# Value product of a head in two bursts of three chunks, and the rounding of the keys dealt out anew between ScalarE, Pool and VectorE

## The chip, the cores and the metric

One core of a Trainium2 chip runs one program. The metric is device time in microseconds, and the number given for a kernel is the median of its runs. The engines are TensorE (PE, with its weight loads shown apart as PEld), VectorE (DVE), ScalarE (ACT), GpSimd (POOL) and SyncE (SP), which issues most transfers. Each runs its own list of instructions in order, and they meet at semaphores.

## What is computed

Attention over 16 heads (batch 2, 8 heads) of 768 positions and 64 dimensions, with a mask from hashes, and then two feed-forward layers over the result. All data is float32.

```python
q_bits = (np.einsum('bhsd,dk->bhsk', q, proj) > 0)      # 6 bits; k_bits likewise
mask = q_bucket[:, :, :, None] == k_bucket[:, :, None, :]
scores = np.where(mask, scale * q @ k.T, -1e9)
attn = softmax(scores);  out = attn @ v                 # per head, 768 x 768 weights
h = np.maximum(np.maximum(x @ w1, x @ w2), x @ w3);  x = h @ w_out
h = x @ w_in;  g = piecewise quadratic of h;  out = g @ w_out
```

## The kernel before

The program has two stages. The attention stage takes about the first 270 us of the profiled execution, the feed-forward layers take the rest, and the change touches only the first.

**Slots.** A head's 768 queries are six tiles of 128, and the stage is a row of slots, one per tile: slot 0 to slot 5 of head 0, then of head 1, and so on. Each engine has a function `slots` that lists its work slot by slot, and pairs of heads 2 to 6 run in a loop. The work of a tile is spread over later slots:

- Slot s of head h, on PE: scores of tile s (`score_unit`, four matmuls of 384 columns, L818 and L821) into one of two score buffers. So a score unit waits for the exponential of two slots earlier, which frees its buffer (`exp_done`).
- DVE then takes the row maximum (`maximum`, L667) and ACT the exponential with the row sum (`exponentials`, L484). Each third slot DVE makes the reciprocals of three row sums (`statistics`).
- Three slots later POOL multiplies the weights by the reciprocals (`normalise`, L374).
- Six slots later PE transposes the tile (`transpose_half`, six transposes of 128 columns, L790). The first three go to one PSUM bank that ACT copies out (`bring_first`, L474), the other three to another that DVE copies out (`bring_second`, L644). There is one bank of each kind, so the transposes of a slot wait for the two copies of the slot before (`copied_first`, `copied_second`).
- Twelve slots later PE multiplies one chunk of the transposed weights by the values (`attend`, L803): two matmuls, one for each half of the queries, each into its own 64 columns of the array. Each float32 matmul here is two instructions, so a chunk is four rows of the trace.
- Eighteen slots later, in slots 0 and 1, ACT copies the head's result out (`evict`, L497).

**Preparation of the next head.** Queries and keys are needed as a rounded part and a remainder. In slot 0 ACT rounds the next head's queries (`round_queries`, L461) and POOL scales and rounds its keys (`round_keys`, L356). In slot 1 POOL makes the queries' remainder (`cut_queries`, L362) and DVE the keys' (`cut_keys`, L626). In slot 3 PE multiplies both with the hash projection (`sum_bits`, eight matmuls, L775 to L778), which waits for both remainders (`q_low`, `k_low`), and DVE thresholds the sums (`take_bits`, L634); a transfer on SP's queue then moves some of the bits into place for the next head's scores.

On ACT, a slot is `bring_first`, `exponentials`, then in slot 0 the rounding, then in slots 0 and 1 the eviction. On DVE it is `maximum`, `statistics` (slots 0 and 3), `bring_second`, then in slot 1 `cut_keys` and in slot 3 `take_bits`. On PE it is the scores, the hash sums (slot 3), the transposes, the value product. These orders are written out by hand, and no engine passes over a waiting instruction of its own.

Heads 0 and 1 have no value product beside them, and head 0 has no transposes either. After head 15's scores there are six slots with transposes of head 15 and the value product of head 14, and then the value product of head 15 alone.

Of the kernel before, what the change touches and what calls it, by code (L numbers as in the profile page):

```python
# [25 lines left out]
ALU = mybir.AluOpType  # L26
ACT = mybir.ActivationFunctionType
AX = mybir.AxisListType
F32 = mybir.dt.float32
F32R = mybir.dt.float32r  # L30

P = 128
# [14 lines left out]
def program(nc, BITS, q_t, k_t, v_r, proj, w_up, w_mid, w_in, w_out, out):  # L47


    HEADS, D, S = q_t.shape[0], q_t.shape[1] // 2, q_t.shape[2]  # L50
    TILES = S // P
    HALF = S // 2
    GROUP = TILES // 2
    PAIRS = HEADS // 2
    SLOTS = 2 * TILES
# [29 lines left out]
    def sem(name):  # L85
        return keep(nc.semaphore(name))
# [116 lines left out]
    stats_parts = sem("stats_parts")  # L203
    stats_ready = sem("stats_ready")
    normalised = sem("normalised")
    transposed = sem("transposed")
    copied_first = sem("copied_first")
    copied_second = sem("copied_second")
# [121 lines left out]
    def _(pool):  # L330
        def gate(n):


            nc.gpsimd.tensor_tensor(gate_cell[0:1, n:n + 1], identity[0:1, 1:2], identity[0:1, 1:2], ALU.add)  # L334
# [13 lines left out]
        nc.gpsimd.affine_select(out=identity[:, :], in_=identity[:, :], compare_op=ALU.not_equal, fill=1.0,  # L348
                                base=0, pattern=[[-1, P]], channel_multiplier=1).then_inc(pool_consts, 1)

        def round_keys(pair, h, n, free):
            pool.wait_ge(k_loaded[n], 16 * pair + 16)
            if not free:
                pool.wait_ge(scores_ready, TILES * h - TILES)
            gate(3)
            nc.gpsimd.tensor_scalar(k_main[n][:, :], k_raw[n][:, :], SCALE, 1.0,  # L356
                                    ALU.mult, ALU.mult).then_inc(k_high, 1)

        def cut_queries(h, n):

            pool.wait_ge(q_high, h + 1)
            nc.gpsimd.tensor_tensor(q_main[n][0:D, :], q_raw[n][0:D, :], q_main[n][0:D, :].bitcast(F32),  # L362
                                    ALU.subtract).then_inc(q_low, 1)

        def normalise(pair, s, unguarded):

# [23 lines left out]
        def slots(pair, begun, last):  # L390
            for s in range(SLOTS):
                n, i = s // TILES, s % TILES
                h = 2 * pair + n
                more = not (last and n == 1)
                if i == 0 and more:
                    round_keys(pair + n, h + 1, 1 - n, begun == 0 and n == 0)
                if i == 1 and more:
                    cut_queries(h + 1, 1 - n)
                if begun or s >= LAG_NORM:
                    normalise(pair, s, not begun and s == LAG_NORM)  # L400
                if begun >= 2:
                    split_out(pair, s)
# [55 lines left out]
    def _(act):  # L458
        def high_of(out, in_):

            return nc.scalar.activation(out, in_, ACT.Copy)  # L461

        def round_queries(pair, n):
            act.wait_ge(q_loaded[n], 16 * pair + 16)
            high_of(q_main[n][:, :], q_raw[n][:, :]).then_inc(q_high, 1)

        def bring_first(pair, s, begun):

            u = s - LAG_T
            head, at = u // TILES, slice((u % TILES) * P, (u % TILES + 1) * P)  # L470
            act.wait_ge(transposed, 2 * SLOTS * pair + (2 * u + 1))
            if u % TILES == 0 and begun + head >= 2:
                act.wait_ge(attended, 2 * pair + (head - 1))
            nc.scalar.activation(pt[head % 2][:, 0:GROUP, at],  # L474
                                 transpose_bank(0).rearrange("p (c q) -> p c q", q=P),
                                 ACT.Copy).then_inc(copied_first, 1)

        def exponentials(pair, s, bringing):

            i = s % TILES  # L480
            act.wait_ge(max_ready, SLOTS * pair + (s + 1))
            if bringing:
                act.wait_ge(transposed, 2 * SLOTS * pair + (2 * (s - LAG_T) + 2))
            nc.scalar.activation(weights[:, i, :].rearrange("p (j k) -> p j k", j=2),  # L484
                                 bank[:, 2 * (i % 2):2 * (i % 2) + 2, 0:HALF], ACT.Exp,
                                 bias=minus_max[:, s:s + 1],
                                 accum_out=row_sum[:, s:s + 1]).then_inc(exp_done, 1)
# [12 lines left out]
        def slots(pair, begun, last):  # L500
            for s in range(SLOTS):
                n, i = s // TILES, s % TILES
                bringing = begun or s >= LAG_T
                if bringing:
                    bring_first(pair, s, 2 * begun)
                exponentials(pair, s, bringing)
                if i == 0 and not (last and n == 1):
                    round_queries(pair + n, 1 - n)
                if i < 2 and SLOTS * begun + s >= LAG_OUT:
                    evict(pair, s, begun)  # L510

# [5 lines left out]
        nc.scalar.activation(k_main[0][:, :], k_raw[0][:, :], ACT.Copy, scale=SCALE).then_inc(k_high, 1)  # L517
        act.wait_ge(q_high, 1)
        high_of(q_mask[0][D:P, :], q_main[0][D:P, :].bitcast(F32)).then_inc(high_moved[0], 16)
        slots(0, 0, False)  # L520
        slots(1, 1, False)
        with act.Fori(2, PAIRS - 1) as pair:
# [60 lines left out]
    def _(dve):  # L583
# [37 lines left out]
        nc.vector.tensor_tensor(q_main[0][0:D, :], q_raw[0][0:D, :], q_main[0][0:D, :].bitcast(F32),  # L621
                                ALU.subtract).then_inc(q_low, 1)

        def cut_keys(h, n):
            dve.wait_ge(k_high, h + 1)
            nc.vector.scalar_tensor_tensor(k_mask[n][D:P, :], k_raw[n][D:P, :], SCALE, k_main[n][D:P, :].bitcast(F32),  # L626
                                           ALU.mult, ALU.subtract).then_inc(k_low, 1)

        def take_bits(h, n):

            dve.wait_ge(bits_summed, h + 1)
# [38 lines left out]
        def slots(pair, begun, last):  # L670
            for s in range(SLOTS):
                n, i = s // TILES, s % TILES
                h = 2 * pair + n
                more = not (last and n == 1)
                maximum(pair, s)
                if s % GROUP == 0 and (begun or s):
                    statistics(pair, s)
                if begun or s >= LAG_T:
                    bring_second(pair, s, 2 * begun)
                if i == 1 and more:  # L680
                    cut_keys(h + 1, 1 - n)
                if i == HASH and more:
                    take_bits(h + 1, 1 - n)

        cut_keys(0, 0)
        dve.wait_ge(mask_zeros[0], 3)
        take_bits(0, 0)
        dve.wait_ge(first_bits_summed, 1)
        nc.vector.tensor_scalar(q_mask[0][D // 2:D, :].rearrange("p (j k) -> p j k", j=2),
# [73 lines left out]
    def _(pe):  # L763
# [29 lines left out]

        def attend(pair, s):

            head, c = s // TILES - LAG_PV // TILES, s % TILES
            n = head % 2
            if c == 0:
                pe.wait_ge(copied_first, SLOTS * pair + TILES * (head + 1))
                pe.wait_ge(copied_second, SLOTS * pair + TILES * (head + 1))  # L800
                pe.wait_ge(v_loaded[n], 16 * pair + (16 * (head // 2) + 16))
            for j in two:
                done = mm(bank[j * D:(j + 1) * D, 6 + n, 0:HALF], v_raw[n][:, c, :],  # L803
                          pt[n][:, c, j * HALF:(j + 1) * HALF], start=c == 0, stop=c == TILES - 1)
            if c == TILES - 1:
                done.then_inc(attended, 1)

        def score_unit(pair, h, n, i, t, free):
# [180 lines left out]
```

## Time and profile before

| What | Value |
|---|---|
| median of 3 runs | 753.27 us (752.59 to 754.41) |
| profiled execution, its own time | 753.02 us |
| its span, first to last instruction | 751.2 us |
| mean granted TensorE clock | 0.993 of full speed |
| busy: PE, PEld | 729.0 us (97%), 625.5 us (83%) |
| busy: DVE, POOL, ACT | 440.9 (59%), 393.4 (52%), 308.1 (41%) us |
| chain that ended last, shares | PE 77%, DVE 11%, ACT 6%, issue 4%, DMA 1% |

The profiled execution is 0.25 us under the median. Matmuls are pipelined, so PE counts as busy even where one could have started earlier; how long a piece of work holds PE is read from the start of one group of matmuls to the start of the next.

### The profile page before, as it was taken

How to read it: one execution, taken by the hardware profiler on the slowest of the kernel's cores; microseconds unless marked ns; L12 is line 12 of the kernel's file. 1: busy time of each engine (PE TensorE's matmuls, PEld its weight loads, DVE VectorE, ACT ScalarE, POOL GpSimd, SP SyncE). 2: the span in 40 equal slices, each digit the busy share in tenths (PEclk: the TensorE clock that was granted, in tenths of full speed). 3: DMA queues.
4: the chain of work that ended last, by engine and by line, in shares of the span. 5: the costliest groups of instructions: out<-in, count | busy, mean ns of one | idle time of the engine just before them, and what ended most of it. 6: DMA issues, size and time to landing. Idle time of an engine off the chain costs nothing.

```text
span 751.2 us, 12397 instructions
## 1 busy us (share of the span) xinstructions
PE 729.0 (97%) x3988; PEld 625.5 (83%) x3988; DVE 440.9 (59%) x690; ACT 308.1 (41%) x604; POOL 393.4 (52%) x457
## 2 busy tenths in 40 slices
PE   6799999999999999999999999989999999999997
PEld 5666677667766689999989899969999999999996
DVE  6888888888887535442255555562544225555554
ACT  3566666676666621111243434331111123434343
POOL 5666867768676645243564545460433355545441
PEclk8999999999999999999999999999999999999999
DMA  4223222232223021111122211313111122211212
GB/s 164 58 58 109 86 66 67 70 113 74 65 67 104 26 85 42 63 42 46 47 84 70 70 56 56 126 42 126 56 49 42 49 70 68 72 56 56 65 33 84
DMA packets 22458, 52.17 MB, mean 69 GB/s; under 512 B 2740, under 2 KB 4916, under 8 KB 22440
## 3 DMA queue, kind: packets, MB, share of 16 engines
q1 hardware_dynamic: 20712, 48.80, 21.2%
q10 hardware_dynamic: 1728, 3.15, 1.1%
q8 instruction: 9, 0.15, 0.1%
q14 instruction: 9, 0.07, 0.0%
HBM read 45.29 MB, written 3.15 MB: 64 GB/s over the span
## 4 chain that ended last, share of the span: by engine, by line
PE 77%; DVE 11%; ACT 6%; issue 4%; DMA 1%; DVEq 0%; SPq 0%; ACTq 0%
PE bank L862 15%; PE bank L864 15%; PE bank L863 15%; PE bank L803 10%; PE bank L790 8%; PE bank L818 7%; DVE work_c L746 6%; PE bank L821 4%; DVE work_a L743 3%; ACT work_a L563 2%; ACT g_high L461 2%; ACT work_b L561 1%; PE bank L775 1%; PE bank L778 1%; PE bank L776 1%
## 5 line engine op out<-in xcount | busy, mean ns | idle before, releaser
L334 POOL TENSOR_TENSOR gate_cell<-identity 1x1 f32<-1x1 f32 x137 | 26.3, 192 | 328.7 <-PE bank L864 251.2
L746 DVE TENSOR_TENSOR work_c<-work_a,work_b 128x384 f32<-128x384 f32 x64 | 82.2, 1285 | 73.8 <-ACT work_a L563 73.8
L667 DVE TENSOR_REDUCE minus_max<-bank 128x1 f32<-128x768 f32 x96 | 91.7, 956 | 35.0 <-PE bank L821 32.7
L374 POOL TENSOR_SCALAR weights<-weights,row_inv,row_uniform 128x768 f32<-128x768 f32 x96 | 104.6, 1094 | 0.0
L484 ACT ACTIVATE weights<-bank,minus_max 128x768 f32<-128x768 f32 x96 | 86.4, 900 | 41.1 <-DVE minus_max L667 41.1
L424 POOL TENSOR_TENSOR ring_low<-ring_raw,ring_high 128x512 fp32r<-128x512 f32 (+2 forms) x52 | 99.6, 1915 | 4.3
L862 PE MATMUL bank<-x_high,ring_high 128*128 x288 | 96.7, 336 | 0.0
L863 PE MATMUL bank<-x_low,ring_high 128*128 x288 | 96.6, 335 | 0.0
L864 PE MATMUL bank<-x_high,ring_low 128*128 x288 | 96.5, 335 | 0.0
L862 PE MATMUL bank<-y_high,ring_high 128*128 128x384 f32 x256 | 86.9, 339 | 1.6 <-ACT work_b L561 1.6
L864 PE MATMUL bank<-y_high,ring_low 128*128 128x384 f32 x256 | 86.8, 339 | 0.0
L863 PE MATMUL bank<-y_low,ring_high 128*128 128x384 f32 x256 | 86.7, 339 | 0.0
L803 PE MATMUL bank<-pt,v_raw 128*64 128x384 f32 x384 | 81.9, 510 | 0.0
L790 PE MATMUL bank<-identity,weights 128*128 128x128 f32 x576 | 79.4, 273 | 1.7 <-DVE pt L644 1.6
L862 PE MATMUL bank<-out_high,g_high 128*128 128x512 f32 x192 | 75.1, 391 | 4.6 <-DVE g_low L750 4.6
L818 PEld LDWEIGHTS bank<-k_mask,q_mask 128*128 128x128 f32 x192 | 29.2, 190 | 57.6 <-issue 51.7
L864 PE MATMUL bank<-out_high,g_low 128*128 128x512 f32 x192 | 76.0, 396 | 0.0
L790 PEld LDWEIGHTS bank<-identity,weights 128*128 128x128 f32 x576 | 68.1, 140 | 9.1 <-issue 3.0
L863 PE MATMUL bank<-out_low,g_high 128*128 128x512 f32 x192 | 75.5, 393 | 0.0
L461 ACT ACTIVATE g_high<-work_c 128x384 fp32r<-128x384 f32 x64 | 33.6, 525 | 88.4 <-DVE work_c L746 88.4
L474 ACT ACTIVATE pt<-bank 128x384 f32<-128x384 f32 x96 | 47.0, 490 | 53.5 <-PE bank L790 52.5
L561 ACT ACTIVATE work_b<-bank,minus_one 128x384 f32<-128x384 f32 x64 | 37.4, 584 | 76.0 <-DVE work_a L743 76.0
(109 smaller groups left out, 1395.1 us busy)
## 6 DMA issues: line engine op xcount, KB each, us to landing
ring_raw<-w_up SPq DMA_DIRECT2D x12, 768.0 KB, 4.4
ring_raw<-w_in SPq DMA_DIRECT2D x32, 256.0 KB, 2.7
out_raw<-w_out SPq DMA_DIRECT2D x32, 256.0 KB, 2.6
q_raw<-q_t SPq DMA_DIRECT2D x16, 384.0 KB, 3.4
k_raw<-k_t SPq DMA_DIRECT2D x16, 384.0 KB, 4.1
v_raw<-v_r SPq DMA_DIRECT2D x16, 192.0 KB, 2.4
ring_raw<-w_mid SPq DMA_DIRECT2D x8, 384.0 KB, 3.0
out<-staged ACTq DMA_DIRECT2D x12, 256.0 KB, 2.5
```

Of the source, the lines that this page charges most:

```text
L374: nc.gpsimd.tensor_scalar(w, w, row_inv[:, col:col + 1], row_uniform[:, col:col + 1], ALU.mult, ALU.add).then_inc(normalised, 1)
L424: nc.gpsimd.tensor_tensor(ring_low[n][:, 0:cols], ring_raw[n][:, 0:cols], ring_high[n][:, 0:cols].bitcast(F32), ALU.subtract).then_inc(rin ...
L461: return nc.scalar.activation(out, in_, ACT.Copy)
L484: nc.scalar.activation(weights[:, i, :].rearrange("p (j k) -> p j k", j=2), bank[:, 2 * (i % 2):2 * (i % 2) + 2, 0:HALF], ACT.Exp, bias=mi ...
L667: nc.vector.tensor_reduce(minus_max[:, s:s + 1], bank[:, 2 * (i % 2):2 * (i % 2) + 2, 0:HALF], AX.XY, ALU.max, negate=True).then_inc(max_r ...
L746: nc.vector.tensor_tensor(work_c[:, j, :], work_a[:, j, :], work_b[:, j, :], ALU.add).then_inc(g_ready, 1)
L790: done = nc.tensor.transpose(transpose_bank(j)[:, c * P:(c + 1) * P], weights[:, u % TILES, k * P:(k + 1) * P], identity[:, :])
L803: done = mm(bank[j * D:(j + 1) * D, 6 + n, 0:HALF], v_raw[n][:, c, :], pt[n][:, c, j * HALF:(j + 1) * HALF], start=c == 0, stop=c == TILES ...
L818: mm(score_bank(i % 2, j), q_mask[n][:, tile], k_mask[n][:, j * HALF:(j + 1) * HALF], start=True, stop=False)
L862: mm(out, w_pair[0], x_pair[0], start=start, stop=False)
L863: mm(out, w_pair[0], x_pair[1], start=False, stop=False)
L864: return mm(out, w_pair[1], x_pair[0], start=False, stop=stop)
```

## The change

On PE, `attend` does nothing in slots 0, 1, 3 and 4, and takes chunks 0 to 2 in slot 2 and chunks 3 to 5 in slot 5. ACT scales the next head's keys in place (`k_raw`) and then rounds them into `k_main`, both in slot 0 behind the exponential, the second waiting for the first; its rounding of queries moves from slot 0 to slot 5 of the head before. POOL no longer rounds keys; it makes the queries' remainder in slot 0 and the keys' remainder in slot 1, the latter as a subtraction of the scaled keys. DVE's `cut_keys` goes, except for head 0.

```diff
 # POOL
-        def round_keys(pair, h, n, free):
-            pool.wait_ge(k_loaded[n], 16 * pair + 16)
...
-            nc.gpsimd.tensor_scalar(k_main[n][:, :], k_raw[n][:, :], SCALE, 1.0,
-                                    ALU.mult, ALU.mult).then_inc(k_high, 1)
+        def cut_keys(h, n, done):
+            if done is not None:
+                pool.wait_ge(normalised, done)
+                gate(3)
+            pool.wait_ge(k_high, h + 1)
+            nc.gpsimd.tensor_tensor(k_mask[n][D:P, :], k_raw[n][D:P, :], k_main[n][D:P, :].bitcast(F32),
+                                    ALU.subtract).then_inc(k_low, 1)
+            pool.wait_ge(k_low, h + 1)
+            gate(3)
...
                 if i == 0 and more:
-                    round_keys(pair + n, h + 1, 1 - n, begun == 0 and n == 0)
+                    cut_queries(h + 1, 1 - n)
                 if i == 1 and more:
-                    cut_queries(h + 1, 1 - n)
+                    cut_keys(h + 1, 1 - n, SLOTS * pair + (s - LAG_NORM) if begun or n else None)
 # ACT
+        def round_keys(pair, h, n):
+            act.wait_ge(k_loaded[n], 16 * pair + 16)
+            nc.scalar.activation(k_raw[n][:, :], k_raw[n][:, :], ACT.Copy, scale=SCALE).then_inc(k_scaled, 1)
+            act.wait_ge(k_scaled, h)
+            high_of(k_main[n][:, :], k_raw[n][:, :]).then_inc(k_high, 1)
...
                 exponentials(pair, s, bringing)
+                if i == TILES - 1 and not last:
+                    round_queries(pair + 1, n)
                 if i == 0 and not (last and n == 1):
-                    round_queries(pair + n, 1 - n)
+                    round_keys(pair + n, 2 * pair + n + 1, 1 - n)
 # DVE
-                if i == 1 and more:
-                    cut_keys(h + 1, 1 - n)
 # PE
-            head, c = s // TILES - LAG_PV // TILES, s % TILES
+            head, i = s // TILES - LAG_PV // TILES, s % TILES
             n = head % 2
-            if c == 0:
+            if i % GROUP != GROUP - 1:
+                return
+            if i == GROUP - 1:
...
-            for j in two:
-                done = mm(bank[j * D:(j + 1) * D, 6 + n, 0:HALF], v_raw[n][:, c, :],
-                          pt[n][:, c, j * HALF:(j + 1) * HALF], start=c == 0, stop=c == TILES - 1)
+            for c in range(i - GROUP + 1, i + 1):
+                for j in two:
+                    done = mm(bank[j * D:(j + 1) * D, 6 + n, 0:HALF], v_raw[n][:, c, :],
+                              pt[n][:, c, j * HALF:(j + 1) * HALF], start=c == 0, stop=c == TILES - 1)
```

What stands in a row on PE, from the second half of slot 1's transposes to the end of slot 2 in head 2 (the scores are L818 and L821, the transposes L790, the value product L803); first before:

```order
L790 MATMUL bank<-identity,weights 128x128 [waits copied_second]
L790 MATMUL bank<-identity,weights 128x128 x2
L803 MATMUL bank<-pt,v_raw 64x384 x2
L818 MATMUL bank<-k_mask,q_mask 128x384 [waits exp_done]
L818 MATMUL bank<-k_mask,q_mask 128x384
L821 MATMUL bank<-k_main,q_main 128x384 x2
L790 MATMUL bank<-identity,weights 128x128 [waits copied_first,normalised]
L790 MATMUL bank<-identity,weights 128x128 x2
L790 MATMUL bank<-identity,weights 128x128 [waits copied_second]
L790 MATMUL bank<-identity,weights 128x128 x2
L803 MATMUL bank<-pt,v_raw 64x384 x2
```

and the same stretch after (scores L829 and L832, transposes L798, value product L814, six matmuls for three chunks):

```order
L798 MATMUL bank<-identity,weights 128x128 [waits copied_second]
L798 MATMUL bank<-identity,weights 128x128 x2
L829 MATMUL bank<-k_mask,q_mask 128x384 [waits exp_done]
L829 MATMUL bank<-k_mask,q_mask 128x384
L832 MATMUL bank<-k_main,q_main 128x384 x2
L798 MATMUL bank<-identity,weights 128x128 [waits copied_first,normalised]
L798 MATMUL bank<-identity,weights 128x128 x2
L798 MATMUL bank<-identity,weights 128x128 [waits copied_second]
L798 MATMUL bank<-identity,weights 128x128 x2
L814 MATMUL bank<-pt,v_raw 64x384 [waits v_loaded0,copied_second,copied_first]
L814 MATMUL bank<-pt,v_raw 64x384 x5
```

Slot 1 goes from its transposes straight to the scores of slot 2, and three chunks stand behind the transposes of slot 2.

On ACT, slots 0 and 1 of head 3 (exponential L484, queries' rounding L461, eviction L497, copy of transposes L474), before:

```order
L484 ACTIVATE weights,row_sum<-bank,minus_max 128x768 [waits transposed,max_ready]
L461 ACTIVATE q_main<-q_raw 128x768 [waits q_loaded0]
L497 ACTIVATE x_sum<-bank 64x384 [waits attended]
L474 ACTIVATE pt<-bank 128x3x128 [waits transposed]
L484 ACTIVATE weights,row_sum<-bank,minus_max 128x768 [waits transposed,max_ready]
L497 ACTIVATE x_sum<-bank 64x384
L474 ACTIVATE pt<-bank 128x3x128 [waits transposed]
```

and after (exponential L494, scaling L473, rounding L465, eviction L507, copy L484):

```order
L494 ACTIVATE weights,row_sum<-bank,minus_max 128x768 [waits transposed,max_ready]
L473 ACTIVATE k_raw<-k_raw 128x768 [waits k_loaded0]
L465 ACTIVATE k_main<-k_raw 128x768 [waits k_scaled]
L507 ACTIVATE x_sum<-bank 64x384 [waits attended]
L484 ACTIVATE pt<-bank 128x3x128 [waits transposed]
L494 ACTIVATE weights,row_sum<-bank,minus_max 128x768 [waits transposed,max_ready]
L507 ACTIVATE x_sum<-bank 64x384
L484 ACTIVATE pt<-bank 128x3x128 [waits transposed]
```

Behind the exponential of slot 0 stand two instructions over a whole key tensor where one over the queries stood, and the copy of slot 1's transposes stands behind them; the queries' rounding is behind slot 5's exponential, ahead of these rows.

## Rows read from the trace of the kernel before

**Rows 1.** Timeline of PE in a steady head: start, duration, instruction, count, idle before.

```profile
148.42 0.62 PE L818 MATMUL bank<-k_mask,q_mask 128*128 128x384 f32 x2
...
150.78 0.62 PE L818 MATMUL bank<-k_mask,q_mask 128*128 128x384 f32 x2
...
151.59 0.82 PE L790 MATMUL bank<-identity,weights 128*128 128x128 f32 x6
152.34 0.87 PE L803 MATMUL bank<-pt,v_raw 128*64 128x384 f32 x4
153.13 0.62 PE L818 MATMUL bank<-k_mask,q_mask 128*128 128x384 f32 x2
...
163.97 0.45 PE L818 MATMUL bank<-k_mask,q_mask 128*128 128x384 f32 x1
```

**Rows 2.** Timeline of PE and PEld at the lead-out, after the last scores.

```profile
255.88 0.87 PE L790 MATMUL bank<-identity,weights 128*128 128x128 f32 x6
...
257.48 0.87 PE L790 MATMUL bank<-identity,weights 128*128 128x128 f32 x6
...
264.68 4.86 PE L803 MATMUL bank<-pt,v_raw 128*64 128x384 f32 x28
...
265.79 0.49 PEld L803 LDWEIGHTS bank<-pt,v_raw 128*64 128x64 f32 x4
266.44 0.49 PEld L803 LDWEIGHTS bank<-pt,v_raw 128*64 128x64 f32 x4
```

**Rows 3.** Timeline of PE in head 1, which has no value product beside it.

```profile
25.67 0.58 PE L818 MATMUL bank<-k_mask,q_mask 128*128 128x384 f32 x2 [2.57 <-DMA q_mask<-k_mask]
...
26.44 0.82 PE L790 MATMUL bank<-identity,weights 128*128 128x128 f32 x6
27.02 0.60 PE L818 MATMUL bank<-k_mask,q_mask 128*128 128x384 f32 x2
...
28.84 0.55 PE L790 MATMUL bank<-identity,weights 128*128 128x128 f32 x3 [0.55 <-DVE pt L644]
...
38.48 0.55 PE L790 MATMUL bank<-identity,weights 128*128 128x128 f32 x3 [1.05 <-DVE pt L644]
```

**Rows 4.** Busy time in windows: head 1, then a steady head (PE, PEld, DVE, ACT, POOL, clock).

```profile
24.50:38.50 14.00, 10.42 (x66) 8.95 (x66) 11.73 (x23) 8.64 (x19) 9.65 (x12) 1.00 0.26 75
148.42:163.97 15.55, 15.55 (x94) 10.75 (x92) 12.87 (x24) 10.07 (x22) 10.80 (x14) 1.00 0.26 78
```

**Rows 5.** Timeline of DVE in head 1.

```profile
26.64 0.96 DVE L667 TENSOR_REDUCE minus_max<-bank 128x1 f32<-128x768 f32 x1 [1.81 <-PE bank L821]
...
28.26 0.53 DVE L644 COPY pt<-bank 128x384 f32<-128x384 f32 x1
...
35.72 1.26 DVE L634 TENSOR_SCALAR k_mask<-bank,bit_scale 44x384 fp32r<-44x384 f32 x2
...
37.88 0.55 DVE L644 COPY pt<-bank 128x384 f32<-128x384 f32 x1
```

**Rows 6.** Timeline of ACT in slots 0 and 1 of a steady head.

```profile
150.51 0.90 ACT L484 ACTIVATE weights<-bank,minus_max 128x768 f32<-128x768 f32 x1 [0.18 <-DVE minus_max L667]
...
151.40 0.83 ACT L461 ACTIVATE q_main<-q_raw 128x768 fp32r<-128x768 f32 x1
152.14 0.47 ACT L497 ACTIVATE x_sum<-bank 64x384 f32<-64x384 f32 x1
152.51 0.47 ACT L474 ACTIVATE pt<-bank 128x384 f32<-128x384 f32 x1
152.88 0.89 ACT L484 ACTIVATE weights<-bank,minus_max 128x768 f32<-128x768 f32 x1
```

**Rows 7.** Groups by line and shape: busy us, mean ns of one.

```profile
L626 DVE SCALAR_TENSOR_TENSOR k_mask<-k_raw,k_main 64x768 fp32r<-64x768 f32 x16 | 29.2, 1824 | 0.5
L362 POOL TENSOR_TENSOR q_main<-q_raw,q_main 64x768 fp32r<-64x768 f32 x15 | 27.3, 1823 | 6.9 <-ACT q_main L461 6.9
...
L517 ACT ACTIVATE k_main<-k_raw 128x768 fp32r<-128x768 f32 x1 | 0.8, 844 | 1.5 <-DMA k_raw<-k_t 1.5
```

More of the change, by code:

```diff
@@ L205, in program @@
     normalised = sem("normalised")
+    k_scaled = sem("k_scaled")
     transposed = sem("transposed")
@@ L349, in _ @@
                                 base=0, pattern=[[-1, P]], channel_multiplier=1).then_inc(pool_consts, 1)
-        def round_keys(pair, h, n, free):
-            pool.wait_ge(k_loaded[n], 16 * pair + 16)
-            if not free:
-                pool.wait_ge(scores_ready, TILES * h - TILES)
-            gate(3)
-            nc.gpsimd.tensor_scalar(k_main[n][:, :], k_raw[n][:, :], SCALE, 1.0,
-                                    ALU.mult, ALU.mult).then_inc(k_high, 1)
         def cut_queries(h, n):
@@ L519, in _ @@
         high_of(q_mask[0][D:P, :], q_main[0][D:P, :].bitcast(F32)).then_inc(high_moved[0], 16)
+        round_queries(0, 1)
         slots(0, 0, False)
@@ L622, in _ @@
                                 ALU.subtract).then_inc(q_low, 1)
[L624 to L627, printed above, removed]
         def take_bits(h, n):
@@ L679, in slots @@
                     bring_second(pair, s, 2 * begun)
-                if i == 1 and more:
-                    cut_keys(h + 1, 1 - n)
                 if i == HASH and more:
                     take_bits(h + 1, 1 - n)
-        cut_keys(0, 0)
+        dve.wait_ge(k_high, 1)
         dve.wait_ge(mask_zeros[0], 3)
+        nc.vector.scalar_tensor_tensor(k_mask[0][D:P, :], k_raw[0][D:P, :], SCALE, k_main[0][D:P, :].bitcast(F32),
+                                       ALU.mult, ALU.subtract).then_inc(k_low, 1)
         take_bits(0, 0)
@@ L801, in attend @@
                 pe.wait_ge(v_loaded[n], 16 * pair + (16 * (head // 2) + 16))
-            for j in two:
-                done = mm(bank[j * D:(j + 1) * D, 6 + n, 0:HALF], v_raw[n][:, c, :],
-                          pt[n][:, c, j * HALF:(j + 1) * HALF], start=c == 0, stop=c == TILES - 1)
-            if c == TILES - 1:
+            for c in range(i - GROUP + 1, i + 1):
+                for j in two:
+                    done = mm(bank[j * D:(j + 1) * D, 6 + n, 0:HALF], v_raw[n][:, c, :],
+                              pt[n][:, c, j * HALF:(j + 1) * HALF], start=c == 0, stop=c == TILES - 1)
+            if i == TILES - 1:
                 done.then_inc(attended, 1)
```

## The prediction, made before the kernel ran

> **What bounds the kernel now.** I read the busy shares first, then PE's timeline over one head, then the first head without value products, then the lead-out, and the timelines of DVE and ACT at the places that these pointed to.
>
> In a steady head PE is busy in all of 15.55 us, the others are not [rows 4], and its groups follow each other without a wait: a slot starts at 148.42, the next at 150.78, the next at 153.13, so a slot is 2.355 us; the head that starts at 148.42 ends at 163.97, 15.55 us, and 15.55 - 6 x 2.355 leaves 1.42 for the hash sums [rows 1]. So PE sets the pace, and inside a slot the scores take 0.81, the transposes 0.75, the value product 0.79.
>
> What the reader must see next is what a slot costs without the value product. Head 1 has none: its first slot runs from 25.67 to 27.02, 1.35 us, and the six transposes there hold PE for 0.58 instead of 0.75 [rows 3]. So one chunk in a slot of its own costs 1.00 us, of which only part is multiplication: at the lead-out, where chunks follow each other, one takes 266.44 - 265.79, that is 0.65 us [rows 2]. The remaining 0.35 is paid each time that PE changes to the half-width matmuls and back.
>
> The third thing to see is that PE in head 1 does not run at 1.35 a slot. It stands still twice in the middle of the transposes, 0.55 and 1.05 us, both times for DVE's copy of the slot before [rows 3]. Of 14.00 us it is busy 10.42, at a granted clock of 1.00 [rows 4]. With no chunk in a slot, the copies and exponentials are too slow for PE. In the steady head the 1.00 us of each slot's value product covers these waits.
>
> **The burst, on PE.** Four slots fall to 1.36 each. Two slots hold three chunks: 1.36 + 0.17 (the longer hold of the transposes) + 0.79 + 2 x 0.65 + 0.04 (scores behind it, 0.81 against 0.77) = 3.66. With 1.42 for the hash sums a head is 5.44 + 7.32 + 1.42 = 14.18 us of PE, 1.37 less than 15.55. This is a gain only if PE stays busy, so I lay out one head, with time 0 at the scores of slot 0.
>
> **Slot 1, second half of its transposes.** It needs DVE's copy of slot 0, which stands behind the maximum and the statistics. In head 1 this half started at 28.84, 3.17 us after the head's scores at 25.67 [rows 3]: maximum at 26.64, copy at 28.26 for 0.53 [rows 5]. The change takes nothing out of this chain, since the subtraction that leaves DVE (1.82 us on the mean [rows 7]) stood behind slot 1's copy. PE would get there at 1.40 + 0.77 + 0.29 = 2.46 and waits **0.71**, until 3.17. Before, slot 0's chunk filled that time.
>
> **Slot 2, first half of its transposes.** It needs ACT's copy of slot 1. The exponential of slot 0 starts 2.09 after its scores (150.51 against 148.42 [rows 1, 6]) and holds ACT for 0.89. Then come the scaling of the keys, 0.84 by the one scaled activation of this shape [rows 7], about 0.06 until ACT sees its own semaphore (as 28.26 + 0.53 to 28.84 is 0.05 [rows 3, 5]), the rounding, 0.74 by the queries' rounding (151.40 to 152.14), and the eviction, 0.37 (to 152.51) [rows 6]. The copy starts at 2.09 + 0.89 + 0.90 + 0.74 + 0.37 = 4.99, lasts 0.47 and releases PE at 5.51. PE, from 3.17 + 0.29 + 0.77, stands there at 4.23 and waits **1.28**. Before, only one activation of 0.74 stood there, and slot 1's chunk gave PE 1.00 us more. Queued behind the keys on ACT are the eviction, this copy and slot 1's exponential; the latter ends near 6.4, and slot 3's scores, which need it, come at 5.51 + 0.58 + 0.17 + 2.09 = 8.35, so it costs nothing.
>
> **Slot 5, second half of its transposes.** Slot 3 runs without a wait: scores to 9.16, hash sums to 10.58, transposes to 11.16; slot 4 to 12.51. DVE's copy of slot 3 starts when those transposes are through (0.82 [rows 1], so 11.40) and lasts 0.55; thresholds and the maximum of slot 4 take 2.16 (35.72 to 37.88), the copy of slot 4 another 0.55 [rows 5]. That releases PE near 14.7, where it stands at 12.51 + 0.77 + 0.29 = 13.57: **1.1** us, as the 1.05 seen in head 1 at the same place [rows 3].
>
> **Sum of a head.** 14.18 + 0.71 + 1.28 + 1.1 = 17.27; I take 17.2, that is 1.65 more than 15.55.
>
> **What I cost at nothing.** POOL's remainder of the keys starts when the rounding ends, near 4.8, and takes 1.82 like the queries' [rows 7]; it is there at 6.7, and the hash sums ask at 9.16. That cover is 2.5 us; without it each microsecond would be one of PE's. The tiles that POOL scales behind it are transposed in slots 4 and 5, after 11.9. The queries' rounding in slot 5 lies on ACT beside the burst. SP's order of transfers is unchanged, and the queries' part that it moves becomes ready earlier. The rounding that leaves POOL and the subtraction that leaves DVE shorten nothing that PE waits for in this schedule.
>
> **Sum of the kernel.** Heads 3 to 14: 12 x 1.65 = 19.8. Head 2 has no eviction, which puts ACT 0.37 earlier: 1.3. In head 0 the second exponential stands behind 0.9 us of added key work, in head 1 ACT's wait stands against a subtraction that DVE no longer makes: together 0.5, between -0.5 and 1.5. Head 15 has no keys to prepare and no hash sums: it gains 1.37 and waits 0.71 in slots 1 and 4: 0. Lead-out: 1.60 a slot before (255.88 to 257.48 [rows 2]), 9.6 for six. After, two steps in three go at the pace of the copies, 0.55 + 0.53 + 0.05 = 1.13 [rows 3, 5], so twice 0.29 + 2.26 + 0.29 + 0.17 + 2.09: 10.2, 0.6 more. In all 22.2 on the profiled execution's own 753.02 us (span 751.2, 1.8 around it): 775.2; the median before is 0.25 higher, so **775.5 us**.
>
> **Bounds.** What no row shows is the pair of key activations at this place. From below, the nearest smaller one is the eviction, over half the partitions and columns, 0.37 each: the second wait falls from 1.28 to 0.3, and the kernel to about 763. From above, each taking 0.2 more than the rows gives 781. I take the rows of their own shape. Laid out the same way, head 1 of the kernel before comes out 0.2 us short of its 13.92, so waits are rather longer than I have them: 3 us more in all.
>
> **A rule to weigh.** The trace shows four instructions of a chunk in 0.65 us at the lead-out, 0.16 each, so the two halves of the array take their turns [rows 2]. The Trainium skill (TensorEngine Tiling (Array Packing), Key Properties) says that different tiles can run their matmuls in parallel; by that a burst would shorten by half, and the time would be that of the third rival. The row speaks against it.
>
> **Rivals.**
> - *PE stays the bound.* If the copies kept up, 14 heads would give 1.37 each, 19.2 us, less 0.6 at the lead-out: **735 us**, faster. It decides if ACT's and DVE's copies arrive within the 1.36 us of a slot. For it: PE is the busy engine now. Against it: 0.55 and 1.05 us of waiting in head 1, with less on ACT than there will be.
> - *The keys cost ACT nothing.* Only the two DVE waits remain: 14.18 + 1.8 = 15.98, 0.4 a head, with the ends **760 us**. It decides if the copy of slot 1 is done by 4.2; its predecessors on ACT add up to 5.46.
> - *The two halves run side by side.* 16 heads with 0.32 less for each of six chunks: 31 us off my sum, **744 us**, faster.
> - *The switch is paid as often, or the clock falls.* If the burst kept 0.35 for each chunk, 1.4 more a head: **795 us**. A lower clock would cost as much with a tenth of the PE work at half speed; head 1 waits as much and has 1.00 [rows 4].
>
> **Chances.** My forecast with its bounds 0.81; PE stays the bound 0.05; keys free 0.05; side by side 0.03; upward 0.06. Faster by over 0.2% (about what a measurement of this kernel can tell from no change) 0.08, within it 0.03, slower 0.89. The range of 764 to 787 leaves out the first three rivals, the last, and the outermost of the bounds.
>
> **What would show it.** Right: PE's timeline with slots of 1.36, a value product of 12 instructions in about 2.1 us in slots 2 and 5, and three waits a head: in slots 1 and 5 for DVE's copy, in slot 2 for ACT's copy, with a head of 17.2 us. The page would have PE's busy time shorter in the span's first third and the end some 22 us later, the rest unchanged. Wrong: a head of 14.2 us without idle PE, or ACT's copy of slot 1 starting earlier than 4.5 us after the head's scores. A clock under 1.00 in the heads, or a wait of the hash sums for `k_low`, would make it worse than I say.

## The result and the profile after

The changed kernel takes **781.95 us** in the median of four runs (779.72 to 782.03), the kernel before 753.36 us (752.59 to 754.41): a ratio of 1.037, with a 95% interval of 1.035 to 1.039. It is slower by 28.6 us where I had forecast 22.2. The profiled execution took 782.01 us, its span 780.2.

From the page of the changed kernel: busy times, busy tenths and clock in 40 slices, the chain of work that ended last, and the group of the transposes (busy and mean, then the idle time before them and who ended it).

```profile
PE 722.6 (93%) x3988; PEld 631.0 (81%) x3988; DVE 413.1 (53%) x675; ACT 326.9 (42%) x634; POOL 399.7 (51%) x471
PE   5878888888888889999999999998999999999997
PEclk8799999999999999999999999999999999999999
PE 66%; DVE 17%; ACT 8%; issue 7%; DMA 1%; DVEq 0%; ACTq 0%; SPq 0%
L798 PE MATMUL bank<-identity,weights 128*128 128x128 f32 x576 | 87.6, 281 | 37.3 <-DVE pt L652 21.8
```

PE is busy 6.4 us less than before, in a span 29.0 us longer. The slices in which it stands at 8 instead of 9 are, but for one, those of the attention stage. DVE's share of the chain has risen from 11% to 17%, ACT's from 6% to 8%, and the idle time stands in front of the transposes: this is where the burst has uncovered something.

The timeline of PE over one steady head of the changed kernel, the head that starts at 165.17 (start, duration, instruction, count, idle before and what ended it), which answers to [rows 1]:

```profile
165.17 0.62 PE L829 MATMUL bank<-k_mask,q_mask 128*128 128x384 f32 x2
...
166.55 0.60 PE L829 MATMUL bank<-k_mask,q_mask 128*128 128x384 f32 x2
166.99 0.52 PE L832 MATMUL bank<-k_main,q_main 128*128 128x384 f32 x2
167.34 0.49 PE L798 MATMUL bank<-identity,weights 128*128 128x128 f32 x3
168.43 0.55 PE L798 MATMUL bank<-identity,weights 128*128 128x128 f32 x3 [0.60 <-DVE pt L652]
168.73 0.59 PE L829 MATMUL bank<-k_mask,q_mask 128*128 128x384 f32 x2
169.16 0.51 PE L832 MATMUL bank<-k_main,q_main 128*128 128x384 f32 x2
170.73 0.85 PE L798 MATMUL bank<-identity,weights 128*128 128x128 f32 x6 [1.06 <-ACT pt L484]
171.51 2.16 PE L814 MATMUL bank<-pt,v_raw 128*64 128x384 f32 x12
173.60 0.62 PE L829 MATMUL bank<-k_mask,q_mask 128*128 128x384 f32 x2
...
178.59 0.49 PE L798 MATMUL bank<-identity,weights 128*128 128x128 f32 x3
179.91 0.55 PE L798 MATMUL bank<-identity,weights 128*128 128x128 f32 x3 [0.83 <-DVE pt L652]
180.39 2.16 PE L814 MATMUL bank<-pt,v_raw 128*64 128x384 f32 x12
182.47 0.62 PE L829 MATMUL bank<-k_mask,q_mask 128*128 128x384 f32 x2
```

A head is 182.47 - 165.17 = 17.30 us. Twelve rows of value product take 173.60 - 171.51 = 2.09, so the switch of matmul shape is indeed paid twice a head and no longer six times. And three times PE stops in front of a transpose, in slots 1, 2 and 5, twice for DVE's copy and once for ACT's. Nowhere else does it wait in this head.

ACT in slots 0 and 1 of that head (exponential, scaling of the keys, their rounding, eviction, copy of slot 1), and after the dots the last three of the next head; this answers to [rows 6]:

```profile
167.24 0.90 ACT L494 ACTIVATE weights<-bank,minus_max 128x768 f32<-128x768 f32 x1 [0.17 <-DVE minus_max L675]
...
168.13 0.83 ACT L473 ACTIVATE k_raw<-k_raw 128x768 f32<-128x768 f32 x1
169.00 0.84 ACT L465 ACTIVATE k_main<-k_raw 128x768 fp32r<-128x768 f32 x1
169.75 0.47 ACT L507 ACTIVATE x_sum<-bank 64x384 f32<-64x384 f32 x1
170.12 0.47 ACT L484 ACTIVATE pt<-bank 128x384 f32<-128x384 f32 x1
...
186.31 0.84 ACT L465 ACTIVATE k_main<-k_raw 128x768 fp32r<-128x768 f32 x1
187.18 0.48 ACT L507 ACTIVATE x_sum<-bank 64x384 f32<-64x384 f32 x1
187.68 0.49 ACT L484 ACTIVATE pt<-bank 128x384 f32<-128x384 f32 x1
```

The copy starts 170.12 - 165.17 = 4.95 us after the head's scores. In the next head the same queue takes 0.25 more: the eviction begins 0.87 after the rounding instead of 0.75, the copy 0.50 after the eviction instead of 0.37, and the copy stands at 187.68 - 182.47 = 5.21.

Windows of PE, PEld, DVE, ACT, POOL, clock and DMA in the changed kernel: head 1, the head above, the next, and then one head with a slower stretch inside, and that stretch itself (they answer to [rows 4]):

```profile
28.11:41.75 13.64, 12.24 (x68) 10.62 (x69) 11.87 (x22) 10.09 (x22) 10.16 (x12) 0.87 0.23 70
165.17:182.47 17.30, 14.80 (x94) 10.90 (x92) 10.82 (x22) 11.38 (x24) 10.14 (x12) 1.00 0.25 70
182.47:200.06 17.59, 14.81 (x95) 10.92 (x93) 10.82 (x22) 11.68 (x24) 12.83 (x15) 1.00 0.24 69
145.95:165.17 19.22, 16.45 (x94) 11.61 (x93) 10.81 (x22) 11.69 (x24) 12.84 (x15) 0.91 0.21 63
152.30:155.70 3.40, 3.40 (x14) 1.58 (x15) 0.56 (x1) 2.10 (x6) 2.32 (x4) 0.54 0.00 0
```

Heads are 17.30 and 17.58 in turn, and PE is busy in 14.8 of each. Two of the twelve are longer, 19.22 and 18.93, because the granted clock fell to its lower level for 3.4 us inside them.

**Where the 28.6 us are.** By the starts of the heads: the first scores come 1.16 later than before, head 0 loses 1.29, head 1 gains 0.28, head 2 loses 1.71, heads 3 to 14 lose 25.76, head 15 nothing (14.16 against 14.14), the lead-out 0.85 (14.44 against 13.59). That is 30.5 when the feed-forward layers begin (299.97 against 269.47); they give 1.5 back.

### The profile page after: what moved, and what is told of

It is laid out like the page before. It is cut to its first block, busy times and chain, and to the rows that moved or that the text cites. A ratio compares the mean times of both kernels' runs of the same rounds, so it can differ in the third digit from the quotient of the medians.

```text
span 780.2 us, 12422 instructions
## 1 busy us (share of the span) xinstructions
PE 722.6 (93%) x3988; PEld 631.0 (81%) x3988; DVE 413.1 (53%) x675; ACT 326.9 (42%) x634; POOL 399.7 (51%) x471
## 4 chain that ended last, share of the span: by engine, by line
PE 66%; DVE 17%; ACT 8%; issue 7%; DMA 1%; DVEq 0%; ACTq 0%; SPq 0%
PE bank L873 14%; PE bank L875 14%; PE bank L874 14%; PE bank L814 9%; DVE work_c L754 6%; PE bank L798 6%; DVE minus_max L675 4%; PE bank L829 3%; DVE work_a L751 2%; ACT work_a L576 2%; ACT g_high L465 2%; PE bank L832 2%; DVE k_mask L642 2%; DVE pt L652 1%; ACT work_b L574 1%
## 5 line engine op out<-in xcount | busy, mean ns | idle before, releaser
L335 POOL TENSOR_TENSOR gate_cell<-identity 1x1 f32<-1x1 f32 x151 | 28.7, 190 | 311.4 <-PE bank L875 252.0
L798 PE MATMUL bank<-identity,weights 128*128 128x128 f32 x576 | 87.6, 281 | 37.3 <-DVE pt L652 21.8
L798 PEld LDWEIGHTS bank<-identity,weights 128*128 128x128 f32 x576 | 67.9, 142 | 53.0 <-DVE pt L652 29.1
L494 ACT ACTIVATE weights<-bank,minus_max 128x768 f32<-128x768 f32 x96 | 86.2, 898 | 34.8 <-DVE minus_max L675 34.3
L378 POOL TENSOR_SCALAR weights<-weights,row_inv,row_uniform 128x768 f32<-128x768 f32 x96 | 93.0, 973 | 0.0
L484 ACT ACTIVATE pt<-bank 128x384 f32<-128x384 f32 x96 | 46.8, 487 | 70.0 <-PE bank L798 69.6
L814 PE MATMUL bank<-pt,v_raw 128*64 128x384 f32 x384 | 70.9, 508 | 0.0
L465 ACT ACTIVATE g_high<-work_c 128x384 fp32r<-128x384 f32 x64 | 33.6, 525 | 88.5 <-DVE work_c L754 88.5
L652 DVE COPY pt<-bank 128x384 f32<-128x384 f32 x96 | 52.8, 550 | 27.1 <-PE bank L798 26.8
```

Source lines behind the costliest of these rows:

```text
L378: nc.gpsimd.tensor_scalar(w, w, row_inv[:, col:col + 1], row_uniform[:, col:col + 1], ALU.mult, ALU.add).then_inc(normalised, 1)
L652: nc.vector.tensor_copy(pt[head % 2][:, GROUP:TILES, at], transpose_bank(1).rearrange("p (c q) -> p c q", q=P)).then_inc(copied_second, 1)
L798: done = nc.tensor.transpose(transpose_bank(j)[:, c * P:(c + 1) * P], weights[:, u % TILES, k * P:(k + 1) * P], identity[:, :])
```

## The experiments

My theory: the value product of each slot was the cover under which the copies of the slot before arrived. The burst takes the cover from slots 1, 2 and 5 (two waits for DVE, one for ACT), and the keys on ACT make the one for ACT long. Rivals: the keys alone cost as much by another way, or the burst is harmless and the statistics ahead of DVE's copy are to blame, or fewer switches of shape never pay in this kernel.

**Bursts alone.** The kernel before with only the change's `attend`; the keys stay with POOL and DVE.

```diff
-            for j in two:
-                done = mm(... v_raw[n][:, c, :], pt[n][:, c, j * HALF:(j + 1) * HALF] ...)
+            for c in range(i - GROUP + 1, i + 1):
+                for j in two:
+                    done = mm(... v_raw[n][:, c, :], pt[n][:, c, j * HALF:(j + 1) * HALF] ...)
```

> The kernel before with the two bursts of three chunks alone; POOL and DVE prepare the keys as before. Theory (copies too slow for uncovered slots): PE does 14.18 us a head and waits 0.7 in slot 1 and about 1.0 in slot 5 for DVE's copy, and in slot 2 about 0.4 for ACT's copy (2.09 + 0.89 + 0.74 + 0.37 + 0.47 + 0.05 = 4.61 against 4.23), so a head of 16.3 us and about 764 us in all: slower than before, without any of the key work. Rival (the key work on ACT alone makes the loss, the bursts are a gain): about 735 us.

Measured: 767.87 us against 754.14, a ratio of 1.019 (1.016 to 1.021). Heads are 16.44 and 16.70 in turn. PE's timeline, slots 1 and 2 of one head:

```profile
159.42 0.55 PE L790 MATMUL bank<-identity,weights 128*128 128x128 f32 x3 [0.60 <-DVE pt L644]
...
160.85 0.85 PE L790 MATMUL bank<-identity,weights 128*128 128x128 f32 x6 [0.18 <-ACT pt L474]
```

The wait for DVE in slot 1 is the same 0.60, the one for ACT has shrunk from 1.06 to 0.18. So about half of the loss is the bursts' own, 13.7 of 28.6 us, and the keys, dealt out anew, add 17.30 - 16.44 = 0.86 a head through one wait, that for ACT.

**The keys in slot 5.** The whole change, but the keys' scaling and rounding moved on ACT from slot 0 to behind the queries' in slot 5, where PE works on a burst (those for head 1 stand at the start).

```diff
                     round_queries(pair + 1, n)
-                if i == 0 and not (last and n == 1):
-                    round_keys(pair + n, 2 * pair + n + 1, 1 - n)
+                    round_keys(pair + 1, 2 * pair + n + 2, n)
```

> The changed kernel with ACT's scaling and rounding of the keys moved from slot 0 to slot 5 of the head before, beside the second burst (the first head's at the start). Theory: the wait in slot 2 goes (ACT's copy of slot 1 is done near 3.9 us after the head's scores, PE is there at 4.2), the two waits for DVE stay: a head of 16.0 us instead of 17.4, about 763 us. Rival (the two key instructions cost ACT the same wherever they stand, or the bursts are not to blame): within 3 us of the changed kernel, or below 753.

Measured: 760.59 us, a ratio of 1.009 (1.006 to 1.011), steady heads of 16.02 to 16.16. What PE waited for between 60 and 230 us (total, times, longest), first in the changed kernel:

```profile
PE bank L798 <- DVE pt L652: 13.7, 19, 0.8
PE bank L798 <- ACT pt L484: 11.8, 10, 1.3
```

then with bursts alone:

```profile
PE bank L790 <- DVE pt L644: 15.1, 21, 0.8
PE bank L790 <- ACT pt L474: 3.1, 10, 0.4
```

and with the keys in slot 5:

```profile
PE bank L798 <- DVE pt L652: 14.5, 21, 0.9
```

The waits for DVE are the same in all three, 0.7 us each on the mean: they are the bursts'. The wait for ACT goes with the place of ACT's added work: 1.25 us or more a head return when it is moved, with all of it still on ACT. The alternation of 17.30 and 17.58 goes too, so it was in ACT's queue.

**The keys alone.** The changed kernel with the `attend` of before: one chunk in each slot.

> The changed kernel with the value product back at one chunk in each slot. Theory: one chunk a slot covers ACT's longer queue in slot 0 (copy of slot 1 released at 5.5 us, PE there at 5.5), so a steady head stays at 15.55 us and only the first two heads lose some 2 us: 755 us. Rival (the key work on ACT costs by itself): 0.9 us of ACT on each of 14 heads, about 766 us.

Measured: 767.97 us, a ratio of 1.018 (1.015 to 1.021), heads of 16.50 and 16.61. My expectation missed: almost no wait was to be left, and the loss is as large as that of the bursts alone. The rival's 766 us came close, but the wait is not the one for ACT that it speaks of. POOL, DVE and PE around slot 0 of the head that starts at 158.83:

```profile
160.29 1.82 POOL L355 TENSOR_TENSOR q_main<-q_raw,q_main 64x768 fp32r<-64x768 f32 x1 [1.53 <-ACT q_main L465]
```

```profile
160.83 1.31 DVE L661 TENSOR_SCALAR row_alone<-minus_max 128x3 f32<-128x3 f32 x1
162.06 0.15 DVE L663 TENSOR_SCALAR row_uniform<-minus_max 128x3 f32<-128x3 f32 x1
...
162.62 0.56 DVE L652 COPY pt<-bank 128x384 f32<-128x384 f32 x1
```

```profile
163.23 0.55 PE L798 MATMUL bank<-identity,weights 128*128 128x128 f32 x3 [0.76 <-DVE pt L652]
```

DVE's first statistics instruction works on three columns and lasts 0.17 us elsewhere. Here it lasts 1.31, and ends when POOL's subtraction ends (160.29 + 1.82 = 162.11). Behind it stands the copy that PE needs in slot 1. In the full change it happens too, in heads 1 and 2. In head 2 it lengthens PE's wait in slot 1 from 0.6 to 1.81:

```profile
43.72 1.41 DVE L661 TENSOR_SCALAR row_alone<-minus_max 128x3 f32<-128x3 f32 x1
```

```profile
46.17 0.55 PE L798 MATMUL bank<-identity,weights 128*128 128x128 f32 x3 [1.81 <-DVE pt L652]
```

From head 3 on it doesn't happen, by timing alone: in the head shown above POOL's subtraction and DVE's statistics stand so:

```profile
165.26 1.83 POOL L355 TENSOR_TENSOR q_main<-q_raw,q_main 64x768 fp32r<-64x768 f32 x1 [0.60 <-ACT q_main L465]
```

```profile
167.16 0.17 DVE L661 TENSOR_SCALAR row_alone<-minus_max 128x3 f32<-128x3 f32 x1
```

The subtraction is through at 167.09, 0.07 before the statistics begin; in the heads 3 to 14 it is 0.09 at most, and 0.01 or less in some.

**The keys alone, without the overlap.** The kernel of the experiment before, but POOL makes both remainders in slot 1.

```diff
-                if i == 0 and more:
-                    cut_queries(h + 1, 1 - n)
                 if i == 1 and more:
+                    cut_queries(h + 1, 1 - n)
                     cut_keys(h + 1, 1 - n, ...)
```

> As e2 (keys' work dealt out anew, one chunk a slot), with POOL's subtraction for the queries moved from slot 0 to slot 1, ahead of that for the keys. In e2 it ran from 160.29 to 162.11, and DVE's first small statistics instruction, 0.17 us elsewhere, took 1.31 us until 162.06, so that DVE's copy of slot 0 came late for PE. Theory (that overlap on SBUF was e2's whole loss in a steady head): a head of 15.6 us instead of 16.5, about 755 us. Rival (the two key instructions on ACT cost it): still 765 us or more.

Measured: 759.65 us against 753.27, a ratio of 1.008 (1.006 to 1.009), most heads 15.8 and 15.9 in turn, between my two forecasts. So the overlap was 0.7 of the keys' 1.0 us a head. Of the 0.3 that remain, one part is seen in every second head, where PE waits 0.17 for ACT's copy in slot 2, as it does for longer in the full change. The rest lies in slots 2 and 3 (2.45 and 3.95 in the head from 153.48, against 2.36 and 3.76 before), in pauses too short for the trace to name what ended them. Heads 0 and 1 are slower as well (14.45 and 15.26, against 12.49 and 13.92), in part at a lower granted clock (0.62 and 0.90, against 0.73 and 1.00).

**Statistics behind the copy.** The changed kernel, and DVE makes slot 0's statistics behind its copy, which takes 0.66 us from ahead of the copy (167.16 to 167.82 in the changed kernel).

```diff
-                if s % GROUP == 0 and (begun or s):
+                if i == GROUP:
                     statistics(pair, s)
                 ...
                     bring_second(pair, s, 2 * begun)
+                if i == 0 and (begun or s):
+                    statistics(pair, s)
```

> The changed kernel with DVE's statistics of slot 0 put behind its copy of that slot's transposes. Theory (waits in a chain): the wait of 0.7 us in slot 1 goes, but ACT's copy of slot 1, which slot 2 waits for, is not earlier, so slot 2's wait grows by the same 0.7: a head of 17.3 to 17.6 us as now, 782 us with 3 us either way. Rival (each wait has its own price): 0.7 less on 13 heads, about 773 us.

Measured: 782.71 us, a ratio of 1.037 (1.035 to 1.039), heads of 17.30 and 17.58, as in the changed kernel. PE in slot 2 of the head that starts at 182.18:

```profile
188.03 0.85 PE L800 MATMUL bank<-identity,weights 128*128 128x128 f32 x6 [1.76 <-ACT pt L484]
```

The wait in slot 1 is gone from this head, and the one in slot 2 has grown to 1.76: ACT's copy comes at its own time. The waits are links of one chain, and a head is as long as the latest of them makes it.

**Bursts in slots 1 and 4.** The kernel before, its key work untouched, and three chunks each in slots 1 and 4: the burst now follows slot 1's transposes and stands ahead of those of slot 2.

```diff
+            if i % GROUP != 1:
+                return
...
+            for c in range(i - 1, i + 2):
```

> As e8 with the statistics where the kernel before has them. Theory: the wait of 0.7 us in slot 1 stays and the rest is covered: a head of 14.9 us, about 746 us. Rival (the place of the bursts does not matter): 764 to 768 us as with the bursts in slots 2 and 5.

Measured: 747.54 us, a ratio of 0.992 (0.990 to 0.995), heads of 14.90 to 14.99: **faster than before**, by 0.8%, with the interval clear of 1. The rival that fewer switches never pay is out.

**The same with slot 0's statistics behind the copy.** Both edits above, on the kernel before.

> The kernel before with its own key work, the two bursts of three in slots 1 and 4 instead of 2 and 5, and DVE's statistics of slot 0 behind its copy. Theory: the burst of slot 1 stands before the place that waits for ACT, that of slot 4 before the place that waits for DVE, and the late statistics free slot 1: no waits, a head near 14.2 us (PE's own sum), about 736 us. Rival (two bursts leave too many bare slots): a wait of 0.4 us or more in slots 2, 3 or 5 each, a head of 15 us or more, 748 us or more.

Measured: 744.28 us, a ratio of 0.986 (0.984 to 0.988). Heads 2 to 7 are 14.58 to 14.62, and heads 8, 10 and 12 are 15.47, where I expected 14.2 throughout. The edit that gave nothing in the changed kernel gives 0.4 in the shorter heads, because no later wait takes it up. In the longer heads the hash sums wait for the keys' remainder. DVE and POOL around one such remainder, in a shorter head of this kernel:

```profile
178.87 2.65 DVE L626 SCALAR_TENSOR_TENSOR k_mask<-k_raw,k_main 64x768 fp32r<-64x768 f32 x1
```

```profile
178.78 1.82 POOL L362 TENSOR_TENSOR q_main<-q_raw,q_main 64x768 fp32r<-64x768 f32 x1
180.60 2.76 POOL L374 TENSOR_SCALAR weights<-weights,row_inv,row_uniform 128x768 f32<-128x768 f32 x2
```

By itself this DVE instruction takes 0.96 us, as head 0's does in the changed kernel at 7.95. Here it takes 2.65: POOL's subtraction, 0.09 earlier, runs to 180.60, and 0.92 later DVE is done. In a longer head it took 3.53.

**Three bursts of two.** The kernel before, with two chunks each in slots 0, 2 and 4, so that no two bare slots stand in a row.

```diff
+            if i % 2 != 0:
+                return
...
+            for c in range(i, i + 2):
```

> The kernel before with the value product in slots 0, 2 and 4, two chunks each; key work as before. Theory: half the switches go (3 x 0.35 a head), and a covered slot stands before each place where PE waits: slot 0 before slot 1's copy, slot 4 before slot 5's. No waits, a head of 14.5 us, about 739 us: faster than before. Rival (any slot without a value product makes PE wait as long as it saves): 750 us or more.

Measured: 745.12 us against 754.14, a ratio of 0.988 (0.985 to 0.991), heads of 14.61 to 14.80. From window and timeline of the head that starts at 159.08:

```profile
159.08:173.75 14.67, 14.67 (x93) 10.91 (x93) 12.26 (x24) 10.35 (x22) 10.70 (x13) 1.00 0.28 83
```

```profile
160.62 1.51 PE L806 MATMUL bank<-pt,v_raw 128*64 128x384 f32 x8
162.06 0.61 PE L821 MATMUL bank<-k_mask,q_mask 128*128 128x384 f32 x2
```

PE is busy all the time. Three switches fewer give 15.55 - 14.67 = 0.88, that is 0.29 each, and the chunk that joins another adds 1.44 - 0.79 = 0.65. I had expected 739 us. Heads 3 to 14 gain 10.4 us, the kernel 7.5 in its profiled execution: head 2, at 16.44 with a granted clock of 0.90, and head 15 with the lead-out, 1.55 longer than before, gave part of it back, and the steady heads stay 0.1 to 0.3 above the 14.5 that I expected.

**Hash sums behind the transposes.** The kernel with bursts in slots 1 and 4 and late statistics, and in slot 3 the hash sums moved behind the transposes, to give the keys' remainder more time.

```diff
-                if i == HASH and not (last and n == 1):
-                    sum_bits(h + 1, 1 - n, ...)
                 if begun or s >= LAG_T:
                     for j in two:
                         transpose_half(pair, s, j, not begun and s == LAG_T)
+                if i == HASH and not (last and n == 1):
+                    sum_bits(h + 1, 1 - n, ...)
```

> The kernel of the bursts in slots 1 and 4 with late statistics, and in slot 3 the hash sums (1.42 us of PE) behind the transposes instead of ahead of them. If the odd heads of that kernel (15.47 against 14.59) lose their time to the keys' remainder, which DVE makes in 2.65 us beside POOL and which the hash sums wait for with up to 0.55, the six transposes of slot 3 (0.57) now stand in front of that wait, and the hash sums cover DVE's copy of slot 3 as well: heads of 14.3 to 14.8, in the median near 739 us (736 to 742). Rival: the time is lost to the copies in the bare slots alone, and the hash sums stand equally well in either place: heads unchanged, 744 us.

Measured: 756.92 us against 754.02, a ratio of 1.004 (1.003 to 1.006), steady heads of 15.30 to 15.39 and two of 16.2. Missed, and by neither theory. PE in slot 3, and DVE before it:

```profile
188.71 0.55 PE L792 MATMUL bank<-identity,weights 128*128 128x128 f32 x3 [0.65 <-DVE pt L644]
189.01 0.44 PE L777 MATMUL bank<-q_main,proj_head 128*128 128x384 f32 x1
```

```profile
184.56 2.64 DVE L626 SCALAR_TENSOR_TENSOR k_mask<-k_raw,k_main 64x768 fp32r<-64x768 f32 x1
...
188.10 0.55 DVE L644 COPY pt<-bank 128x384 f32<-128x384 f32 x1
```

The long remainder doesn't only make the hash sums wait, it also holds DVE's copy of slot 2, and the hash sums ahead of the transposes were the cover of that copy. It is the theory of the whole study once more, and I had not applied it.

## Why the prediction was right

The direction, the mechanism and the steady head were right. Against the start of a head, in us (a wait is counted from where PE would stand, by 0.29 for three transposes and 0.77 for a slot's scores, as in the prediction):

| Step | Predicted | Measured |
|---|---|---|
| slot 1, second half of the transposes starts | 3.17 | 3.26 |
| its wait | 0.71 | 0.80 |
| slot 2, ACT's copy of slot 1 starts | 4.99 | 4.95, next head 5.21 |
| slot 2's transposes start | 5.51 | 5.56 |
| their wait | 1.28 | 1.23 |
| slot 3's scores start | 8.35 | 8.43 |
| slot 5, second half starts | 14.7 | 14.74 |
| its wait | 1.1 | 1.03 |
| work of PE alone | 14.18 | 17.30 - 3.06 = 14.24 |
| head | 17.27, taken as 17.2 | 17.30 and 17.58 |

**PE's own work** fell as computed, and the two key activations, 0.83 and 0.84, which no row had shown at this place, are those of their own shape. The lower bound, taken from the eviction, is out. **The keys' remainder** on POOL, costed at nothing with a cover of 2.5 us, ends at 169.92 + 1.81 = 171.73, and the hash sums ask at 174.40: the cover is 2.7, and they don't wait. **PE stays the bound** and **the keys cost ACT nothing** fell with the waits of the first timeline; the latter's 760 us is what the kernel with the keys in slot 5 takes. **The two halves side by side** fell too: a chunk still adds 0.65 us in the bursts. Of **the switch is paid as often, or the clock falls**, the first half fell with the 2.09 us of a burst; the second came true, but at 3.3 us in all in the heads 3 to 14. Head 1, whose 1.00 before was my argument against it, ran at 0.87 in the changed kernel.

My reading of head 1 of the kernel before was too broad, though the forecast didn't need it: of the 3.58 us in which PE stood still there (14.00 - 10.42), the two copies made 1.60, DVE's remainder of the keys 0.72, and the transfer ahead of the first scores most of the rest.

The sum was 22.2 where the attention stage lost 30.5. Four terms were off or missing:

- *Heads 3 to 14*, 1.65 each, 19.8: measured 25.76. Of the 5.96 above it, 3.27 are the two falls of the clock, which my sum did not have (19.22 - 17.58 and 18.93 - 17.30), about 0.8 is my rounding from 17.27 to 17.2, and the rest, near 1.9, is mostly ACT's queue being 0.25 longer in every second head. The kernel before has the same in the head after the one that I read: its eviction begins 0.86 after the rounding (166.95 to 167.81) instead of 0.74, its copy 0.51 after that (168.32) instead of 0.37 [rows 6]. Why it is longer there stays open; the profile shows the later starts and no releaser.
- *The first three heads*, 0.5 and 1.3: measured 1.29 - 0.28 + 1.71 = 2.72, and the first scores 1.16 late besides. The 2.72 holds a clock effect that no run separates: head 1 was partly at the lower level, which it was not before. The late start can't be put down to the change: the kernels of this study start their first scores anywhere between 13.2 and 14.4, the bursts in slots 1 and 4 with late statistics at 14.42, with ACT's code of before, the keys without overlap at 13.29, with ACT's code of after.
- *The lead-out*, 0.6: measured 0.85, two steps in three at the pace of ACT's copies, 1.18 to 1.22 each instead of 1.13.
- *The rest unchanged*: the feed-forward layers took 1.5 less; no run tells why.

One thing the prediction left out. It says that what leaves POOL and DVE shortens nothing that PE waits for, and doesn't ask what POOL's subtraction of the queries, which moves from slot 1 to slot 0, next to DVE's statistics, would hold up there. With the value product in every slot it costs 0.7 us a head. In the full change it shows in head 2, where I had laid out a wait for ACT in slot 2 and 1.3 us in all: PE doesn't wait there, but 1.81 for DVE in slot 1, and that the head's 1.71 lies near my 1.3 is luck. From head 3 on it is hidden by 0.09 us or less, because ACT rounds the queries early, beside the long second burst of the head before; head 1, which has no value product, gives head 2 no such burst. That the two parts lose 13.7 and 13.8 us alone and 28.6 together is thus no sum of causes: the keys lose to POOL and DVE when alone, and to ACT's queue together with the bursts.

## What to carry to other kernels

Before work on the bounding engine is gathered into fewer blocks, list which waits each piece was covering: the same saving loses 1.9% with the bursts in slots 2 and 5 and gains 0.8% in slots 1 and 4, where they stand ahead of the place that waits. Moving work to an engine with idle time costs whatever stands behind it in that engine's order, not its share of busy time. And an instruction on POOL is placed against DVE's list as well as against its own due time.

## What the runs showed of the hardware

**POOL and DVE held each other up for whole instructions.** DVE's `scalar_tensor_tensor` of 64 x 768 took 0.96 us by itself, 1.82 on the mean before [rows 7], and 2.65 and 3.53 in the kernel with late statistics; a DVE instruction of three columns took 1.31 instead of 0.17. In the two shown, DVE ended within one own duration of the end of POOL's instruction (162.14 after 162.11, 181.52 after 180.60), and POOL was held the other way as well: two scalings behind its subtraction took 2.76 while DVE ran, and 1.93 in the changed kernel. The Trainium skill (SBUF — State Buffer, SBUF: two separate sides) has a rule for it: DVE and POOL share a pair of ports as an exclusive lock. It concerns a DVE instruction in a two-port mode, or one with two inputs in SBUF against a POOL instruction that reads SBUF; of that and the POOL instruction, the one that starts first "gets the pair for the whole instruction; the other fully blocks". These rows agree with it: the 64 x 768 instruction has two such inputs. In which mode the three-column one ran, which has one, no run shows. In a longer head of the kernel with late statistics, where DVE took 3.53, it came only behind the next POOL instruction as well: POOL's subtraction ended at 165.15, the scaling after it at 166.12, DVE's at 166.94.

**Among the heads 3 to 14 the clock fell only in the two kernels with the longest waits.** PE stands idle 2.3 to 2.8 us of a head in the changed kernel and in the one with statistics behind the copy. Both show two stretches of 3.4 us in the heads 3 to 14 in which the granted clock was at the lower of its two levels, 1.2 GHz, each at a price of 1.6 to 1.7 us. The kernel before and the other kernels of this study, with less idle time in a head, show none there. In the changed kernel's head from 145.95 PE had waited 0.63 and 1.31 us just before. Most heads with the same waits kept the full clock, so the waits alone don't decide it, and what does stays open. In the heads 0 to 2 every kernel of this study was at the lower level for a part of the time, the kernel before too (head 0 at 0.73), and head 2 of the three bursts of two ran at 0.90 though PE waited only 0.57 in it.
